# Transposing attention weights in 64-row halves, one head per PSUM bank

### What is the reference?

```python
block, window = (32, 16)
k_sum = k.reshape(B, H, nb, block, D).max(axis=3)
v_sum = v.reshape(B, H, nb, block, D).mean(axis=3)
scores_l = scale * q @ k.T                       # masked to |i - j| < 16
scores_s = scale * einsum('bhsd,bhnd->bhsn', q, k_sum) + log(block)
a = softmax(concatenate([scores_l, scores_s], axis=-1))
out = a @ concatenate([v, v_sum], axis=2)        # B, H, S, D = 2, 8, 768, 64
...
# then: theta = x @ w_theta; token mixing, channel mixing, gated feed-forward
```

### What was edited?

Before, one transpose turns a whole tile: 128 rows (both heads) against a 128-column identity, and bank `g` holds tiles 3g to 3g+2 with the two heads side by side. After, a transpose turns the 64 rows of one head against a 64-column block of the identity that lies on the same partitions; bank `p` holds head `p` of all six tiles. `weigh` reads its stationary operand from the new place. The evacuation by ScalarE (two copies of 120 x 384) is as it was.

```diff
--- before.py
+++ after.py
@@ -918,10 +918,12 @@
                 pe.wait_ge(probs_done, i * 2 + (h + 1))
                 if not (isinstance(i, int) and i == 0 and h == 0):
                     pe.wait_ge(pt_done, i * 4 + 2 * h)
-                for j in range(h * 2 * GROUP, (h + 1) * 2 * GROUP):
-                    g, w = j % (2 * GROUP) // GROUP, j % GROUP
-                    last = pe.transpose(turned(g)[:, w * P:(w + 1) * P],
-                                        probs[s][:, j * COLS:(j + 1) * COLS], ident[:, :])
+                for w in range(2 * GROUP):
+                    j = h * 2 * GROUP + w
+                    for p in range(2):
+                        last = pe.transpose(turned(p)[:, w * QT:(w + 1) * QT],
+                                            probs[s][QT * p:QT * p + QT, j * COLS:(j + 1) * COLS],
+                                            ident[QT * p:QT * p + QT, QT * p:QT * p + QT])
                 last.then_inc(turned_done, 1)
 
             def weigh(pair, h):
@@ -938,9 +940,8 @@
                         for c in range(2):
                             w = 2 * t + c
                             j = 2 * GROUP * h + w
-                            q0 = w % GROUP * P + r * QT
                             last = pe.matmul(pv(h)[QT * c:QT * c + QT, t, r, :],
-                                             pt[h][w // GROUP][0:COLS, q0:q0 + QT],
+                                             pt[h][r][0:COLS, w * QT:(w + 1) * QT],
                                              vs[s][0:COLS, (j * 2 + r) * DV:(j * 2 + r + 1) * DV],
                                              start=True, stop=True)
                 last.then_inc(pv_done, 1)
```

### What does the profiler show before the change?

The page is one execution under the profiler, slowest core; times in us unless marked ns, Lnnn a source line. Parts: engine busy times, 40 slices in busy tenths (PEclk is TensorE's granted clock), DMA queues, the critical chain, the costliest instruction groups (busy, mean ns, idle before and its releaser), DMA issues.

```text
span 397.4 us, 7240 instructions
## 1 busy us (share of the span) xinstructions
PE 379.2 (95%) x2654; PEld 354.7 (89%) x2654; DVE 188.9 (48%) x469; ACT 138.6 (35%) x280; POOL 205.0 (52%) x170
## 2 busy tenths in 40 slices
PE   7688898988899999999999999999999999999996
PEld 4577787876699999999999999999888999999996
DVE  3658987799954411222113555310237646234222
ACT  1577888487980110311011123322236501111000
POOL 4778762398987760645334767751008287332000
PEclk9899999999999999999999999999999999999999
DMA  8979944334102310011000133241000010001222
GB/s 277 331 217 294 272 125 107 87 87 115 40 2 79 108 26 0 2 53 54 0 0 2 53 82 85 59 119 53 2 0 0 2 36 19 0 0 40 90 89 99
DMA packets 13882, 30.83 MB, mean 78 GB/s; under 512 B 1696, under 2 KB 5024, under 8 KB 13856
## 3 DMA queue, kind: packets, MB, share of 16 engines
q1 hardware_dynamic: 13856, 30.48, 25.5%
HBM read 27.33 MB, written 3.15 MB: 77 GB/s over the span
## 4 chain that ended last, share of the span: by engine, by line
PE 84%; DVE 7%; POOL 4%; DMA 2%; issue 2%; SPq 1%; ACT 0%; DVEq 0%; POOLq 0%
PE ps L890 75%; PE ps L907 4%; PE ps L942 2%; DMA vt<-v_t 2%; PE ps L923 2%; POOL vs L456 1%; POOL vtree L436 1%; DVE turns L786 1%; DVE wrh L659 1%; DVE xth L731 1%; DVE xtl L733 1%; DVE zr L799 1%; SPq L329 1%; DVE ang L790 1%; PE ps L981 1%
## 5 line engine op out<-in xcount | busy, mean ns | idle before, releaser
L810 DVE TENSOR_TENSOR resid<-resid,ps 128x384 f32<-128x384 f32 x32 | 17.7, 552 | 60.5 <-PE ps L890 60.5
L524 POOL TENSOR_TENSOR vnl<-vraw,vnh x12 | 16.9, 1440 | 36.7 <-ACT vnh L646 36.7
L544 ACT ACTIVATE probs<-probs,negmax 128x120 f32<-128x120 f32 x96 | 29.8, 389 | 10.0 <-DVE negmax L699 10.0
L890 PE MATMUL ps<-wsh,vnl 128*128 128x384 f32 (+1 forms) x96 | 32.1, 335 | 0.0
L890 PE MATMUL ps<-wrh,zl 128*128 128x384 f32 (+1 forms) x96 | 32.1, 335 | 0.0
L890 PE MATMUL ps<-wrh,zh 128*128 128x384 f32 (+1 forms) x96 | 32.1, 335 | 0.0
L890 PE MATMUL ps<-wsh,vnh 128*128 128x384 f32 (+1 forms) x96 | 32.1, 335 | 0.0
L890 PE MATMUL ps<-wil,zh 128*128 x96 | 32.1, 335 | 0.0
L890 PE MATMUL ps<-wsl,vnh 128*128 128x384 f32 (+1 forms) x96 | 32.1, 334 | 0.0
L890 PE MATMUL ps<-wrl,zh 128*128 128x384 f32 (+1 forms) x96 | 32.1, 334 | 0.0
L890 PE MATMUL ps<-wih,zh 128*128 x96 | 32.1, 334 | 0.0
(11 more groups left out here) (118 smaller groups left out, 1064.2 us busy)
## 6 DMA issues: line engine op xcount, KB each, us to landing
vs<-v_win SPq DMA_DIRECT2D x8, 585.0 KB, 6.2
kt<-k_t SPq DMA_DIRECT2D x8, 400.0 KB, 5.3
qs<-q_t SPq DMA_DIRECT2D x8, 384.0 KB, 5.4
vt<-v_t SPq DMA_DIRECT2D x8, 384.0 KB, 6.7
out<-resid SPq DMA_DIRECT2D x16, 192.0 KB, 1.9
raw<-w_tokr SPq DMA_DIRECT2D x8, 288.0 KB, 2.8
raw<-w_toki SPq DMA_DIRECT2D x6, 384.0 KB, 3.0
raw<-w_sg SPq DMA_DIRECT2D x8, 288.0 KB, 2.8
```

The source lines that it names most:

```text
L524: pool.tensor_tensor(rows(vnl[b], j, DM), rows(vraw[b], j, DM), rows(vnh[b], j, DM).bitcast(F32), ALU.subtract).then_inc(vnl_done, 1)
L544: last = act.activation(p, p, ACT.Exp, bias=negmax[s][:, j:j + 1], scale=-1.0)
L810: dve.tensor_tensor(resid_tile(k, c), resid_tile(k, c), ps[:, 4 + k, 0:CH], ALU.add).then_inc(mix_used, 1)
L890: last = pe.matmul(dst, a, b, start=n == 0, stop=n == len(every) - 1)
```

### How fast was the old version?

| | |
|---|---|
| time, median of 3 | 400.47 us (400.45 to 401.61) |
| profiled execution, its time | 399.14 us |
| its span | 397.4 us |
| granted TensorE clock, mean | 0.996 of full speed |
| TensorE busy (matmul) | 379.2 us, 95% of the span |
| VectorE / ScalarE / GpSimd busy | 188.9 / 138.6 / 205.0 us |
| share of the chain that ended last, TensorE | 84% |
| of it the transposes (line 923) | 2% |

### What did the forecast say?

The prediction took TensorE to set the attention stage's pace: 16 groups saving 0.24 us each give 3.8 us, half let through, so 400.47 - 1.9 = 398.6 us, range 396.2 to 401.0.

### What happened to the run time?

About level: a run takes 0.45% less time than it did.

The changed kernel takes 399.24 us (median of 18 runs, 397.64 to 402.09) beside 400.98 us for the kernel before (18 runs, 399.24 to 403.69). The ratio is 0.9955, 95% interval 0.9935 to 0.9974, so 1.7 us or 0.45% faster. A later set on another occasion gave 399.59 us beside 400.32 us, ratio 0.9971 (0.9937 to 1.0004), 0.7 us less and only just not clear of no change.

A forecast was written before the change was run, and what follows sets the result against it.

The forecast's parts named there:

- The price of a half transpose: Attention-stage TensorE: 64-column halves near 0.035 us each if the heads overlap; twelve take 0.42 us, saving 0.24 us per group.
- the price of a tiling change that stays: Attention-stage TensorE: six transposes directly after query-key products take 0.80 us instead of 0.66; the extra 0.14 us remains.
- Half of the saving let through: Attention stage: of 3.8 us saved over 16 groups, 1.9 us reaches the kernel time.
- GpSimd's two copies: Between a value product and the next query-key product: copies of 1.48 and 0.91 us make a faster TensorE wait longer.
- The strongest way to the other side: Halves do not overlap, loads about 0.07 us each: group 0.84 us, 0.18 more, kernel 403.4 us; chance of slower 0.13.

### Why was the prediction right, and where its reasons were not?

**Main cause.** The kernel is 1.7 us faster (400.98 to 399.24 us, ratio 0.9955, 0.9935 to 0.9974) because a group of transposes, from its first one to the first value product, takes 0.49 to 0.50 us. It took 0.75 us (first group of a step) and 0.80 us (second group). With the time from the single transpose of the value sums to the first group counted, a step's two groups fell from 0.12 + 0.75 + 0.80 = 1.67 us to 0.21 + 0.50 + 0.49 = 1.20 us; from the first query-key product of a step to its last value products it is 5.27 and 4.81 us, 0.46 us less a step. Two steps of the attention stage fell by 0.44 us only (13.52 to 13.08 us), so about half of the saving arrived: the pace of the stage is set by a ring of waits through ScalarE and GpSimd that passes TensorE in only one step of two.

**The price of a half transpose was right.** The prediction took 0.035 us for each half if the heads overlap, worked out from other products that alternate between parts of the array, and 0.24 us saved per group. Twelve weight loads take 0.43 us, 0.036 us each, and the mean saving is 0.23 us. The products it drew on did not show by themselves that alternating makes products overlap, since it had none in another order to compare them with. That it takes the alternation is shown: with six halves of one head and then six of the other, still each head into its own bank, they take 0.60 us, 0.050 us each, two steps take 13.41 us, and the kernel takes 401.43 us, no faster than before (ratio 1.0007, 0.9983 to 1.0031). Twelve 64-column halves stream as many columns as six of 128, so without overlap little is left. The section Key Properties of the page TensorEngine Tiling (Array Packing) in the Trainium skill says that different tiles load weights and multiply independently; the trace agrees as far as it goes, 0.43 against 0.60 us.

**One term was misplaced.** The prediction kept 0.14 us per second group as the price of a tiling change that stays. Before, a gap of 0.16 us stood ahead of the second group and one of 0.17 us behind every group. After, the gap behind is gone in both groups (0.06 to 0.07 us from the last 64*120 load to the first 120*64 one), and 0.12 us appeared ahead of the first group, behind the one transpose that still uses 128 rows. So a second group saved 0.31 us and a first one 0.16 us where 0.24 us was forecast for each; the sum came out right.

**Half of the saving let through: right in size, but a guess.** The prediction halved the saving without a sum for it, so that the size came out is partly luck. It named GpSimd's two copies, behind a value product, as the place where the other half would be lost. They are only the end of it. In the kernel before, the chain of waits put the value-mean copy (L456) behind TensorE, whose work ended at 46.54 us. GpSimd's own timeline of the kernel before shows that it was busy from its weight operation on:

```profile
43.16 0.73 POOL L421 TENSOR_TENSOR wtl<-raw,wth 128x256 fp32r<-128x256 f32 x1 [1.43 <-ACT wth L566]
43.84 1.01 POOL L436 TENSOR_TENSOR vtree<-vt 128x384 f32<-128x384 f32 x1
44.93 1.39 POOL L436 TENSOR_TENSOR vtree<-vtree 128x192 f32<-128x192 f32 x3
46.41 0.22 POOL L436 TENSOR_TENSOR vsum<-vtree 128x24 f32<-128x24 f32 x1
46.57 1.47 POOL L456 COPY vs<-vmean 24x1560 f32<-24x1560 f32 x1
48.00 0.95 POOL L446 COPY ks<-kmax 128x288 f32<-128x288 f32 x1
```

The line to see is the first: its only idle time, 1.43 us, ended with ScalarE's `wth`, which follows the copies of the second turned half. That gives a ring: second transposes of a step, ScalarE, GpSimd without a pause, the query-key product two steps on. From the value product behind the second group to that query-key product it is 8.25 us before (40.95 to 49.20), 8.26 us with the halves issued head by head (43.84 to 52.10) and 8.27 us after (35.81 to 44.08); the other part is TensorE's in one step, 5.27, 5.15 and 4.81 us. The sums are the periods, 13.52, 13.41 and 13.08 us. The ring crosses TensorE in one step of two, so one step's saving of two counts, 0.46 us against the 0.44 us measured. With GpSimd's weight operation left out of the kernel before, two steps took 12.60 us, TensorE's own pace: the ring was what held it.

**What the prediction did not have.** It took GpSimd's two copies as all that stood in the way. With GpSimd's weight operation left out of both kernels, the changed one still needs 6.19 us a step against 6.30 us, although 5.84 us is the estimate for TensorE's own work there (31.00 to 35.81 us, and the 1.03 us that TensorE takes from the start of the last value products to the next query-key product when it waits for nothing). A second ring, from a query-key product through VectorE's means, masks and key maxima and GpSimd's `ks` to the next step's query-key product, holds it there, with a wait of 0.46 us a step. Behind both come the loads: a second trace of the changed kernel, with the same code, lost 1.2 us in one period (14.31 us) to a `vt` load of 8.74 us.

**Sum.** Over the stage the first traces give 46.35 - 44.96 = 1.39 us, and the medians 1.7 us with an interval of 1.0 to 2.6 us. The second trace of the changed kernel gives only 46.35 - 46.09 = 0.26 us, because of its late loads, and the second set of times 0.7 us. The gain in the time of the whole kernel is therefore known less well than that of a step. What may lie in the steps ahead of 22 us was not isolated, since the second `vt` load landed there between 12.28 and 15.84 us in the eight traces.

The prediction had no term for the granted clock either. In the second set the mean granted clock was 0.991 or more in 23 of 31 executions of the kernel before, but in 3 of 10 of the changed one (7 of 18 in the first set, from 0.990 on). Executions of the kernel before at 0.991 took 400.16 us in the median, and those at 0.987 took 401.49 us. So the changed kernel was measured more often with the longer stretch of half clock and was faster all the same; whether the change brings that stretch about stays open.

The strongest way to the other side, twelve loads at 0.07 us each, a price for which the prediction named no row, did not come: even one after the other they took 0.050 us each.

**Not tried.** Alternating halves into one and the same bank. By head, neighbouring halves share both their rows and their bank; alternating, they differ in both. So the runs show that order matters with separate banks, not which of the two, the other rows or the other bank, lets the halves overlap, nor that separate banks are needed. The section Gotcha 1: PSUM Pressure of the same page of the Trainium skill says that different row tiles can't access one bank at the same time. No run here shows it.

### What carries over to other kernels?

A transpose whose input splits by rows into two independent halves can be issued as alternating halves, each half into a bank of its own; it is the alternation that pays most (0.43 against 0.60 us for twelve), and a single full-height instruction ahead of them costs a gap of its own (0.12 us here). Before a saving is put through to the end, look for rings that cross several engines and count in how many steps of their period they pass the shortened part. A chain that names one engine as the releaser may hide another that was busy without a pause up to the same moment: its own timeline, followed back to its last idle time, tells.

### What did the runs show of the hardware that was not expected?

The gap between weight loads of different shapes depends on the two neighbours: 0.17 us from 128*120 to 120*64, 0.16 us from 64*64 to 128*120 or 64*120, 0.12 us from 128*24 to 64*120, but only 0.07 us from 64*120 to 120*64 (42.13 + 0.43 to 42.63).

The granted clock was 0.50, the 1.2 GHz level, for 3 to 10 us between 11 and 25 us in every trace looked at, after TensorE had stood idle for 1.0 to 2.8 us waiting for the first loads or sums (in one trace already during such a wait). In the first trace after it lasted from about 14 to 24.5 us, in the second from 13.5 to 20 us; in the one before, about 16 to 19.5 us. With GpSimd's weight operation left out it fell again behind waits for `ks` of 1.94 us (changed kernel, 24 to 28 us) and 2.04 us (kernel before, 59 to 63 us), while waits of up to 1.5 us in the middle of the stage left it at full speed. Its length differs between two traces of the same code, yet it was long more often with the changed kernel, as told above, and executions with more of it took longer, 401.49 against 400.16 us for the kernel before.
